# Second network of a fused Fourier filter and two MLPs: the four token sums of the second tile pair placed two a step in the third and fourth step of the first pair

**Profiler page.** The page is one execution under the profiler, slowest core; times in us unless marked ns, Lnnn a source line. Parts: engine busy times, 40 slices in busy tenths (PEclk is TensorE's granted clock), DMA queues, the critical chain, the costliest instruction groups (busy, mean ns, idle before and its releaser), DMA issues.

```text
span 2318.0 us, 30745 instructions
## 1 busy us (share of the span) xinstructions
PE 2300.4 (99%) x10669; PEld 1905.2 (82%) x10669; DVE 1536.3 (66%) x2516; ACT 1204.0 (52%) x2259; POOL 76.7 (3%) x137
## 2 busy tenths in 40 slices
PE   9999999999999999999999999999999999999999
PEld 6788888888888888888888878888888888888887
DVE  5657755566556665555546777777777777777776
ACT  5646655555555554444444445555555555555554
POOL 3100010000000000000000000000000000000000
PEclk9999999999999999999999999999999999999999
DMA  9724332333333323001002101001011011010000
GB/s 292 201 70 130 110 106 85 95 101 104 108 88 101 106 82 115 24 24 37 24 19 74 51 0 37 13 25 37 1 37 37 1 37 37 1 37 28 10 19 19
DMA packets 88345, 146.14 MB, mean 63 GB/s; under 512 B 10092, under 2 KB 39500, under 8 KB 88192
## 3 DMA queue, kind: packets, MB, share of 16 engines
q1 hardware_dynamic: 79760, 129.88, 17.6%
q0 software_dynamic: 8432, 14.31, 2.3%
HBM read 97.49 MB, written 46.66 MB: 62 GB/s over the span
## 4 chain that ended last, share of the span: by engine, by line
PE 97%; DMA 1%; ACT 1%; issue 1%; DVE 1%; SPq 0%; POOL 0%; ACTq 0%; DVEq 0%
PE psum L1434 31%; PE psum L1436 31%; PE psum L1435 31%; PE psum L1553 2%; DMA B_here_scratch<-b_out 1%; PE psum L1455 1%; ACT turned L817 0%; PE psum L1443 0%; DMA zq_raw<-z_scratch 0%; ACT z_raw L817 0%; PE psum L1506 0%; DMA b_in<-B_here_scratch 0%; PE psum L1494 0%; DMA out<-o_plain 0%; PE psum L1484 0%
## 5 line engine op out<-in xcount | busy, mean ns | idle before, releaser
L1204 DVE SCALAR_TENSOR_TENSOR prod<-psum,act_out 128x512 f32<-128x512 f32 (+1 forms) x384 | 260.9, 679 | 465.6 <-ACT act_out L910 465.1
L910 ACT ACTIVATE act_out<-psum 128x512 f32<-128x512 f32 (+1 forms) x384 | 226.2, 589 | 516.5 <-PE psum L1436 514.7
L1434 PE MATMUL psum<-g_hi,m_hi 128*128 128x512 f32 (+1 forms) x768 | 307.1, 400 | 1.8 <-ACT z_raw L817 1.6
L1434 PE MATMUL psum<-v_hi,m_hi 128*128 128x512 f32 (+1 forms) x768 | 298.5, 389 | 0.2 <-DVE v_lo L1102 0.2
L1436 PE MATMUL psum<-g_hi,m_lo 128*128 128x512 f32 (+1 forms) x768 | 297.1, 387 | 0.0
L1436 PE MATMUL psum<-v_hi,m_lo 128*128 128x512 f32 (+1 forms) x768 | 297.1, 387 | 0.0
L1435 PE MATMUL psum<-v_lo,m_hi 128*128 128x512 f32 (+1 forms) x768 | 296.9, 387 | 0.0
L1435 PE MATMUL psum<-g_lo,m_hi 128*128 128x512 f32 (+1 forms) x768 | 295.5, 385 | 0.0
L1102 DVE TENSOR_TENSOR g_lo<-prod,g_hi 128x512 fp32r<-128x512 f32 (+1 forms) x408 | 270.3, 662 | 1.1 <-ACT g_hi L817 1.0
L817 ACT ACTIVATE g_hi<-prod 128x512 fp32r<-128x512 f32 (+1 forms) x408 | 248.5, 609 | 0.9 <-DVE prod L1238 0.9
L1434 PE MATMUL psum<-g_hi,m_out 128*128 128x512 f32 (+1 forms) x576 | 222.3, 386 | 0.4 <-DVE g_lo L1102 0.4
(11 more groups left out here) (128 smaller groups left out, 4024.1 us busy)
## 6 DMA issues: line engine op xcount, KB each, us to landing
filt_in<-filt SPq DMA_DIRECT2D x36, 512.0 KB, 3.9
z_scratch<-z_raw SPq DMA_DIRECT2D x23, 512.0 KB, 3.0
zq_raw<-z_scratch SPq DMA_DIRECT2D x44, 256.0 KB, 3.4
x_in<-x SPq DMA_DIRECT2D x48, 192.0 KB, 2.9
A_scratch<-a_out SPq DMA_DIRECT2D x48, 192.0 KB, 2.1
a_in<-A_scratch SPq DMA_DIRECT2D x36, 256.0 KB, 3.4
B_scratch<-b_out SPq DMA_DIRECT2D x36, 256.0 KB, 2.1
b_in<-B_scratch SPq DMA_DIRECT2D x96, 96.0 KB, 2.5
```

The costliest lines, as they stand in the source:

```text
L910: nc.scalar.activation(act_out[n % 2][:, 0:w], psum[:, n % 3, 0:w], ACT.Relu).then_inc(relu_done, 1)
L1204: nc.vector.scalar_tensor_tensor(out=prod[n % 2][:, 0:w], in0=psum[:, n % 3, 0:w], scalar=0.0, in1=act_out[n % 2][:, 0:w], op0=ALU.max, op ...
L1434: nc.tensor.matmul(dst, wh, vh, start=start, stop=False, skip_group_check=True)
```

**Timings so far.**

- median of 3 runs: 2316.73 us (2314.38 to 2321.11)
- the profiled execution: 2319.82 us, span 2318.0 us
- PE busy: 2300.4 us (99%)
- DVE busy: 1536.3 us (66%)
- ACT busy: 1204.0 us (52%)
- chain that ended last: PE 97%, DMA 1%, ACT 1%, issue 1%, DVE 1%
- a full step of the first pair (from one `d_full` on DVE, at 1418.14 us, to the next, at 1425.62 us): 7.48 us, 33 matmuls on PE
- token differences (L1278): 44, of 683 ns each

**Reference program.**

```python
X = np.fft.rfft(x, axis=1)                       # x: 4 x 3008 x 256
y = np.fft.irfft(X * F, n=3008, axis=1)          # filter, then 12032 tokens of 256
x = np.square(np.maximum(y @ w_in, 0)) @ w_out   # first network, 256 -> 2048 -> 256
g = x @ w_gate                                   # second network, 256 -> 1536 -> 256
out = (g * sigmoid(g) * (x @ w_val)) @ w_out2
```

**Change tried.** The four differences of the second pair (k + 1 = 1) were made one a step in steps 1, 2, 3 and 4 of the first pair (k = 0). Now steps 2 and 3 make two each, and steps 1 and 4 none. The differences of later pairs stay where they were. The work is the same.

```diff
@@ vector engine, pair loop @@
                 quad_swish(s, 0)
                 if s:
                     quad_low(s - 1, 0)
-                if k + 1 < DOUBLES and 1 <= f < 5:
+                if k == 0 and f in (2, 3):
+                    sum_t(1, 2 * f - 4)
+                    sum_t(1, 2 * f - 3)
+                elif 0 < k < DOUBLES - 1 and 1 <= f < 5:
                     sum_t(k + 1, f - 1)
                 if k + 1 < DOUBLES and 5 <= f:
                     low_zq(k + 1, f - 5)
```

**Forecast.** TensorE was taken to bound the pair loop. Losses of 3.4 us (wait) and 2.9 us (lower clock) made 6.3 us; 2316.7 - 6.3 = 2310.4, taken as 2310.8 us, range 2307.5 to 2314.5.

**After the run.** The edit hardly moved the run time (-0.23%).

| | before | after |
|---|---|---|
| median of 9 runs each | 2315.11 us (2312.62 to 2321.11) | 2310.37 us (2308.87 to 2314.04) |
| ratio, 95% interval | | 0.9977 (0.9967 to 0.9987) |
| profiled execution | 2319.82 us, span 2318.0 us | 2314.04 us, span 2312.2 us |
| TensorE waits after 1300 us | 3.3 us for `d_full`, 0.2 us for `prod`, 0.4 us for `g_lo` | 0.2 us for `prod`, 0.4 us for `g_lo` |

The account below looks back on a forecast made before the run.

Parts of the forecast that it names:

- The wait costs 3.4 us: TensorE, start of first pair: around p4's wait for `d_full`, 3.65 us pass between matmuls where 0.23 would do, 3.4 us lost.
- The lower clock behind it costs 2.9 us more: TensorE behind the `d_full` wait: the next 14 matmuls take 6.07 us where 3.2 would do, 2.9 us more lost.
- The time, 2310.8 us: Whole kernel: 2316.7 - 6.3 = 2310.4 us, taken as 2310.8 since unprofiled runs may wait less for the loads.
- The first difference, one step later, finds its data there: VectorE, step 2 of first pair: it starts at about 1335.8 us, over 2 us after the loads landed by 1333.4.
- The strongest way to no gain: Second pair's loads land after step 2 has begun, the wait moves, the clock falls again: about 2318 us; no separate chance.
- Two differences in a step are hidden: VectorE, steps 2 and 3: one more 0.68 us operation; `d_full` some 0.4 us later, covered by TensorE's 2.0 us before p4.
- `d_full`, behind the first difference, comes late: VectorE, first pair's start: the difference heads the queue 4.47 us until loads land; `d_full` follows late, p4 waits 3.26 us.
- Leaving step 4 free only relieves ScalarE: Step 4 of first pair: without the fourth difference only ScalarE is relieved, which nobody waits for; no gain counted.
- The chances: Whole kernel: faster by over 0.3% 0.34, within 0.3% 0.63, slower by over 0.3% 0.03.

**Why the prediction was right.**

The main cause of the gain is one wait. Before, in step 1 of the first pair (the steps count from 0), VectorE sat idle 4.47 us ahead of the first token difference until the loads of the second pair had landed; the operation behind it, which makes `d_full`, came late, and TensorE, 99% busy, waited 3.26 us for it at the product p4. With the first difference alone moved out of that step the kernel took 2310.64 us; with it alone left there, and all else changed, 2315.47 us; the change itself takes 2310.37 us and the kernel before 2315.11 us.

- "The wait costs 3.4 us." Right. Three traces of a kernel with the wait show 3.4, 2.9 and 3.3 us from matmul to matmul beyond the usual 0.23. The runs that keep a full clock price it apart from the clock: 17 of 86 runs of the kernel before have a mean clock that rounds to 1.0, with a median of 2313.35 us; the 16 of 20 such runs of the changed kernel have 2310.33 us. That is 3.0 us for the wait, good to about 1 us, since a mean clock that rounds to 1.0 can hide that much.
- "The lower clock behind it costs 2.9 us more." The mechanism is right, the size was that of one trace. In that trace 14 matmuls ran at the slow pace; in two others 8 and about 6, which cost 1.7 and 1.5 us. The median of all 86 runs is 1.9 us above that of the full-clock ones. This is the term that was mis-sized: 1.5 to 1.9 us in the typical run, not 2.9. The other two traces give 2.9 + 1.7 = 4.6 us and 3.3 + 1.5 = 4.8 us in all, against 4.7 us measured. In the first trace both terms were at their largest of the three; it took 2319.82 us, where the median is 2315.3 us. It also ran at a mean clock of 0.77 from 60 to 75 us, which has nothing to do with the wait; the traced run of the changed kernel did so too, and these two, equal in this, differ by 5.8 us.
- The time, 2310.8 us, came closer than the gain did, and that was luck. The 6.3 us were taken from 2316.7 us, the median of three runs, which lies 1.4 us above the 2315.3 us of 86 runs. A start too high by 1.4 us and a gain too large by 1.6 us all but cancelled: 2310.4 us by the sum, 2310.37 us measured.
- That the idle time takes the clock down was shown by filling it. Ten useless matmuls put into the wait left VectorE's stall as it was (4.34 us) and TensorE's wait at 0.87 us, and 8 of 11 runs kept the full clock. Fifteen, which filled it, did the same for the clock, 8 of 11 runs again, but no gain was left: 2314.97 us. Of the unchanged kernel's runs only 17 of 86 kept it. What the traces don't show is why a wait of 2.9 to 3.4 us did it in all three traces and one of 1.9 us did not. The Trainium skill, in "TensorE: Matmul & The Clock Gate", section "Part 1: The HAM clock gate", gives two levels, 1.2 and 2.4 GHz, set by how busy TensorE has been recently, and says that the number of slow matmuls at the start of one and the same kernel differs from run to run. The traces agree on the levels, 0.51 and 1.00 of full speed at either side of the change of pace, and show such a spread behind a wait within the kernel too: about 6, 8 or 14 slow matmuls.
- "The first difference, one step later, finds its data there." Right: it started at 1336.66 us without a stall, nearly 3 us after the last load had landed (issued at 1328.7 us, at most 5.0 us on the way). The strongest way to no gain that was named, loads that land only after step 2 has begun, was tried: with the loads issued 7 us later against the steps, VectorE stalled 2.67 us, TensorE waited 1.9 us, and the time rose to 2313.53 us, 2.4 us above the changed kernel beside it. So the way was a real one, and it needed loads some microseconds later than they are. Its price was set too high, about 2318 us: the wait was shorter than the old one and the clock stayed up.
- "Two differences in a step are hidden." Right. `d_full` came 0.42 us later in its step, where some 0.4 was forecast, and ended 0.75 us before TensorE wanted it. With all four in one step TensorE idled 0.6 us for it, and the kernel took 2311.51 us.
- "`d_full`, behind the first difference, comes late." Right, and it is the order in the queue that does it: with the difference placed behind `d_full` in that same step the kernel took 2311.21 us. The Trainium skill, in "TensorE: Matmul & The Clock Gate", section "Architectural detail", calls VectorE's queue strict first in, first out. The traces agree: `d_full`, which needs nothing of the loads, stood behind the stalled difference in all five traces with the stall in step 1.
- "Leaving step 4 free only relieves ScalarE." Right: with the fourth difference left there ScalarE waited 2.6 us, and the time was 2310.64 us.
- The chances, most on within 0.3%, rested on a gain of 6.3 us against a bound of 6.95. The bound is 0.3% of 2316.7 us. The measured 0.23% is on that side; the smaller clock term put it further inside.

**What to carry to other kernels.**

An operation that waits for a DMA holds up everything behind it in the same queue. Put it behind the operation that the critical engine waits for, or a step later; or ask whether the load itself must wait as long as it does, since here the loads had waited for two stores whose source only the third difference overwrites, and with the loads issued ahead of them, and no difference moved, the kernel took 2310.23 us, the whole gain. When a gap on TensorE is closed, count the slow matmuls behind it too, but from several traces: one trace gave 2.9 us, the others 1.7 and 1.5, the median run 1.9. Useless matmuls in a gap can give back no more than that clock term; neither number of them tried here, 10 or 15, gained clear of the noise.

**What the runs showed of the hardware that was not expected.**

- The cost of the lower clock is not the same from run to run of one program: 14, 8 and about 6 slow matmuls behind waits of 3.4, 2.9 and 3.3 us. The longest wait had the longest slow stretch, but the order of the other two is reversed.
- Shorter idle times mostly left the clock alone. Behind 0.6, 0.9 and 1.9 us of waiting the traced runs stayed at 1.00, and 8 of 10, 8 of 11 and 8 of 11 runs had a mean of 1.0, as many as without any wait (16 of 20).
- The same four loads of 256 KB needed 6.1 to 6.5 us from the first issue to the last landing in the five traces where VectorE stalled for them in step 1 (6.5 us in the first, 1326.94 to 1333.42). They needed 5.1 us when issued 10 us behind the last two stores, and about 5.2 us when issued ahead of them. In the five they were issued 3.3 to 3.4 us behind the first of those stores. Whether that nearness is the cause was not tried.
